# Retention attention computed in parts of 64 tokens, with all its matmuls in quarters of the TensorE array

## The diff under test

Each chunk of 128 tokens is handled as two parts of 64. Each part has its own 64 x 64 scores for a head and its own keys x values, and a second state, `state_mid`, stands between the parts. All four kinds of matmul then use 64 rows and 64 columns of the array and stream 64 columns. Keys x values moves from `attn_out` into `attn_scores`, so its operands and the scaled values are waited for there. In `attn_out` a step semaphore lies between the first and the later writers of each quarter. VectorE masks all scores in one instruction and makes `state_mid` behind it; ScalarE decays the state at an earlier place, also once for chunk 0 of a batch. Both layouts of the keys come in one load, and the values, the keys and the queries are loaded in another order, the first chunk of a later batch earlier.

```diff
@@ -113,19 +115,21 @@
         Z = XOP + 7 * 2 * SEQ * 4
         q_cols = sb("q_cols", Z, [P, 2, D])
-        k_cols_sb = sb("k_cols", Z + 4096, [P, D])
-        k_rows_sb = sb("k_rows", Z + 6144, [P, 2, D])
-        t_raw = sb("t_raw", Z + 10240, [P, 3, 2, TB])
-        probs = sb("probs", Z + 19456, [P, 2, PAIRS, CHUNK])
+        keys_1 = sb("keys", Z + 4096, [P, 2, D])
+        v_rows = sb("v_rows", Z + 8192, [P, 2, D])
+        t_raw = sb("t_raw", Z + 12288, [P, 3, 2, TB])
+        probs = sb("probs", Z + 21504, [P, 2, PAIRS, PART])
         state = sb("state", Z + 23552, [P, PAIRS, HD])
-        consts = sb("consts", Z + 25600, [P, HEADS + CHUNK + PAIRS + PAIRS * CHUNK])
+        state_mid = sb("state_mid", Z + 24576, [P, PAIRS, HD])
+        consts = sb("consts", Z + 25600, [P, HEADS + PART + PAIRS + PAIRS * CHUNK])
         x_raw = sb("x_raw", Z + 28224, [P, 4, 2, TB])
         u_buf = sb("u_buf", Z + 40512, [P, 2, TB])
         g_buf = sb("g_buf", Z + 43584, [P, 2, 3, TB])
         g_last = sb("g_last", Z + 52800, [P, TB])
-        k_cols_2 = sb("k_cols_2", Z + 40512, [P, D])
-        k_rows_2 = sb("k_rows_2", Z + 43584, [P, 2, D])
+        keys_2 = sb("keys_2", Z + 40512, [P, 2, D])
         fold_sb = sb("fold_sb", Z + 48192, [P, 2, D])
         half = sb("half", Z + 54848, [P, 2])
         unit_stage = sb("unit_stage", Z + 24576, [P, UNIT_OPS, 256])
...
@@ -297,19 +303,18 @@
             return (a + r) % 2
-        def y_of(a, r):
+        def y_of(a, r, u):
             o = out_place(a, r)
-            return ps[HD * o:HD * o + HD, Y + r, a // 2 * CHUNK:(a // 2 + 1) * CHUNK]
-
-        def kv_of(a, r):
-            return ps[HD * r:HD * r + HD, KV, 2 * CHUNK + a * HD:2 * CHUNK + (a + 1) * HD]
-
-        def k_cols(n):
-            return k_cols_2[:, :] if n < CPB and n % 2 else k_cols_sb[:, :]
-
-        def kv_rows(n):
-            return k_rows_2[:, :, :] if n < CPB and n % 2 else k_rows_sb[:, :, :]
+            at = r * CHUNK + a // 2 * PART
+            return ps[HD * o:HD * o + HD, Y + u, at:at + PART]
+        def kv_of(a, r, u):
+            return ps[HD * r:HD * r + HD, Y + u, 2 * CHUNK + a * HD:2 * CHUNK + (a + 1) * HD]
+        def keys(n):
+            return keys_2 if n < CPB and n % 2 else keys_1
         def second_place(n):
@@ -350,29 +355,27 @@
                 else:
                     sp.dma_start(out2_at((out2_raw, w3_raw), j, LO), w_out2_d[j]).then_inc(weights_loaded[j], 16)
-            def load_k_cols(n):
+            def load_keys(n):
                 place, turn = second_place(n)
                 if n >= 2:
                     sp.wait_ge(scores_done, n - 1 if n < CPB or n == CPB else n)
-                sp.dma_start(k_cols(n), chunks_d[n, :, 1, :]).then_inc(k_loaded[place], 16)
+                sp.dma_start(keys(n)[:, :, :], chunks_d[n, :, 1:3, :]).then_inc(k_loaded[place], 16)
             def load_q(n):
                 if n >= 2:
                     sp.wait_ge(attn_done, n - 1)
                 sp.dma_start(q_cols[:, n % 2, :], chunks_d[n, :, 0, :]).then_inc(q_loaded[n % 2], 16)
-            def load_kv(n):
-
-                place, turn = second_place(n)
+            def load_v(n):
                 if n >= 2:
-                    sp.wait_ge(attn_done, n - 1 if n < CPB or n == CPB else n)
-                sp.dma_start(kv_rows(n), chunks_d[n, :, 2:4, :]).then_inc(kv_loaded[place], 16)
+                    sp.wait_ge(attn_done, n - 1)
+                sp.dma_start(v_rows[:, n % 2, :], chunks_d[n, :, 3, :]).then_inc(v_loaded[n % 2], 16)
             def load_chunk(n):
-                load_k_cols(n)
+                load_v(n)
+                load_keys(n)
                 load_q(n)
-                load_kv(n)
             def load_unit(unit):
                 if UP_UNIT + 6 <= unit < DOWN_UNIT:
...
@@ -494,9 +498,12 @@
                                  ).then_inc(weights_loaded[STAGED_UNIT % 8], 16)
                 if LAST - 6 <= n:
                     load_unit(DOWN_UNIT + n - (LAST - 6))
-                if more and q == 0:
-                    load_chunk(CPB * (b + 1))
+                if more and 1 <= q < CPB:
+                    load_v(chunk + 1)
+                    load_q(chunk + 1)
                 if more and q == QUADS - 1:
+                    if b < BATCH - 2:
+                        load_chunk(CPB * (b + 2))
                     store_g(C12, n - 1)
                     store_g(C21, n - 1)
                     store_g(C11, n)
@@ -508,19 +515,15 @@
                         store_g(C21, n - 2)
                         store_g(C11, n - 1)
                         if more:
-                            load_k_cols(chunk + 1)
-                            load_q(chunk + 1)
+                            load_keys(chunk + 1)
                         store_g(C22, n - 1)
                     if n > 0:
                         store_g(C12, n - 1)
+                    if more and (1 if b == 0 else 2) <= q < CPB:
+                        load_keys(chunk + 1)
                     store_g(C11, n)
-                    if more and (1 if b == 0 else 2) <= q < CPB:
-                        load_k_cols(chunk + 1)
-                        load_q(chunk + 1)
                     if n > 0:
                         store_g(C21, n - 1)
-                    if more and 1 <= q < CPB:
-                        load_kv(chunk + 1)
                     store_g(C22, n)
                 if LAST - 5 <= n < LAST - 1:
@@ -601,48 +604,81 @@
         @block.tensor
         def _(pe):
             def attn_scores(n):
                 before = n - 1
                 parity = n % 2
                 place, turn = second_place(n)
-                pe.wait_ge(q_loaded[parity], 16 * (n // 2 + 1))
                 pe.wait_ge(k_loaded[place], 16 * (turn + 1))
+                pe.wait_ge(v_scaled, n + 1)
                 if n > 0:
                     pe.wait_ge(y_scaled, n)
+                    pe.wait_ge(mid_ready, n)
                     if before % CPB < CPB - 1:
                         pe.wait_ge(state_added, (CPB - 1) * (before // CPB) + before % CPB + 1)
                 for a in range(PAIRS):
-                    for h in range(2):
-                        rows = slice(HD * h, HD * h + HD)
-                        last = nc.tensor.matmul(ps[:, Y + h, a * P:(a + 1) * P],
-                                                k_cols(n)[rows, a * P:(a + 1) * P],
-                                                q_cols[rows, parity, a * P:(a + 1) * P],
-                                                start=True, stop=True)
+                    for u in range(1 if n % CPB == CPB - 1 else 2):
+                        rows = slice(PART * u, PART * u + PART)
+                        for r in range(2):
+                            head = slice(head_of(a, r) * HD, (head_of(a, r) + 1) * HD)
+                            nc.tensor.matmul(kv_of(a, r, u), keys(n)[rows, 1, head], v_rows[rows, parity, head],
+                                             start=True, stop=True)
+                pe.wait_ge(q_loaded[parity], 16 * (n // 2 + 1))
+                for a in range(PAIRS):
+                    for r in range(2):
+                        rows = slice(HD * r, HD * r + HD)
+                        for u in range(2):
+                            tokens = slice(a * CHUNK + u * PART, a * CHUNK + (u + 1) * PART)
+                            last = nc.tensor.matmul(ps[PART * u:PART * u + PART, Y + r, a * PART:(a + 1) * PART],
+                                                    keys(n)[rows, 0, tokens], q_cols[rows, parity, tokens],
+                                                    start=True, stop=True)
                 last.then_inc(scores_done, 1)
             def attn_out(n):
                 parity = n % 2
                 in_batch = n % CPB
                 pe.wait_ge(probs_ready, n + 1)
-                pe.wait_ge(v_scaled, n + 1)
-                if in_batch > 1:
-                    pe.wait_ge(state_decayed, (CPB - 2) * (n // CPB) + in_batch - 1)
-
-                heads = [(a, (a + i) % 2) for a in range(PAIRS) for i in range(2)]
+                pe.wait_ge(mid_ready, n + 1)
                 if in_batch > 0:
-                    for a, r in heads:
-                        rows = slice(HD * r, HD * r + HD)
-                        nc.tensor.matmul(y_of(a, r), state[rows, a, :], q_cols[rows, parity, a * P:(a + 1) * P],
-                                         start=(a < 2), stop=False, skip_group_check=True)
-                if in_batch < CPB - 1:
-                    for a, r in heads:
-                        head = slice(head_of(a, r) * HD, (head_of(a, r) + 1) * HD)
-                        nc.tensor.matmul(kv_of(a, r), kv_rows(n)[:, 0, head], kv_rows(n)[:, 1, head],
-                                         start=(in_batch == 0 and a == 0), stop=True, skip_group_check=True)
-                for a, r in heads:
+                    pe.wait_ge(state_decayed, (CPB - 1) * (n // CPB) + in_batch)
```

(105 more changed lines are left out.)

## The program it belongs to

```python
gamma = 1.0 - 2.0 ** (-5.0 - np.arange(H))            # one decay per head
for t in range(S):                                     # B=4, H=8, S=768, D=64
    state = gamma * state + k[:, :, t] (outer) v[:, :, t]
    y[:, :, t] = (q[:, :, t] @ state) / sqrt(D)
x = y as [B*S, H*D]                                    # 3072 x 512
h = x @ w_in                                           # 512 -> 2048
x1 = piecewise_gate(h) @ w_out                         # 2048 -> 512
out = ((x1 @ w1) * (x1 @ w2)) @ w3 @ w_out2            # 512 -> 1024 -> 1024 -> 512
```

## Where the time went without the edit

| what | value |
| --- | --- |
| median of 3 runs | 961.6 us (960.78 to 964.24) |
| the profiled execution, its time and its span | 961.97 us, 960.2 us |
| PE busy, matmuls | 950.8 us (99%), 6322 |
| DVE busy | 680.3 us (71%) |
| ACT busy | 519.4 us (54%) |
| the products of the expert layers (L683, L754) | 830.3 us of PE |
| attention groups L616, L634, L639, L644 | 27.9 + 13.3 + 13.7 + 25.3 us of PE |
| DVE busy from 279.20 to 283.50 us | 3.85 of 4.30 us |
| granted TensorE clock | 1.00 of full speed |

### One profiled run, no edit

One profiled execution on the slowest core, in us unless ns is written; L12 is line 12 of the kernel. 1 busy time (PEld: TensorE's weight loads), 2 busy tenths in 40 slices (PEclk: granted clock), 3 DMA queues, 4 the chain that ended last, 5 costly groups with the idle time before them and its releaser, 6 DMA issues.

```text
span 960.2 us, 16381 instructions
## 1 busy us (share of the span) xinstructions
PE 950.8 (99%) x6322; PEld 914.1 (95%) x6322; DVE 680.3 (71%) x947; ACT 519.4 (54%) x840; POOL 134.2 (14%) x140
## 2 busy tenths in 40 slices
PE   9999999999999999999999999999999999999998
PEld 7779999999999998999999999999999999999998
DVE  5687768567658658998769598877455464698874
ACT  4456768668767889644444444535123142455453
POOL 1544100000100343000000021630000003200000
PEclk9999999999999999999999999999999999999999
DMA  9835444543543585353352623531221115445331
GB/s 339 272 138 201 157 169 148 191 157 126 188 167 107 181 283 164 125 203 127 107 206 84 230 93 139 175 123 59 83 91 58 50 55 174 156 165 198 133 114 66
DMA packets 78637, 144.01 MB, mean 150 GB/s; under 512 B 7520, under 2 KB 47200, under 8 KB 78560
## 3 DMA queue, kind: packets, MB, share of 16 engines
q1 hardware_dynamic: 76752, 140.61, 42.4%
q10 hardware_dynamic: 1808, 2.36, 0.7%
HBM read 90.51 MB, written 52.43 MB: 149 GB/s over the span
## 4 chain that ended last, share of the span: by engine, by line
PE 88%; DVE 6%; DMA 3%; issue 1%; ACT 1%; SPq 0%; ACTq 0%; DVEq 0%
PE ps L683 46%; PE ps L754 32%; PE ps L671 3%; PE ps L616 3%; PE ps L644 2%; DVE x_parts L1387 2%; DMA g_scratch<-g_buf 1%; DVE weights L1271 1%; PE ps L639 1%; DMA w_raw<-in_w 1%; PE ps L634 1%; DVE raw L1366 1%; DVE weights L1277 0%; DMA g_scratch<-g_last 0%; PE ps L657 0%
## 5 line engine op out<-in xcount | busy, mean ns | idle before, releaser
L683 PE MATMUL ps<-x_parts,weights 128*128 128x384 f32 x2688 | 478.6, 336 | 2.1 <-DVE g_buf L1339 1.3
L683 PEld LDWEIGHTS ps<-x_parts,weights 128*128 128x128 f32 x2688 | 463.9, 188 | 10.3 <-issue 3.8
L754 PE MATMUL ps<-x_parts,weights 128*128 128x384 f32 x2016 | 351.7, 334 | 2.2 <-DVE x_parts L1387 1.9
L754 PEld LDWEIGHTS ps<-x_parts,weights 128*128 128x128 f32 x2016 | 349.2, 188 | 4.4 <-DVE x_parts L1387 2.7
L957 ACT CAST x_parts<-raw 128x768 fp32r<-128x768 f32 x168 | 139.9, 838 | 159.8 <-PE ps L754 137.6
L1387 DVE TENSOR_TENSOR x_parts<-raw,x_parts 128x768 fp32r<-128x768 f32 x168 | 161.4, 964 | 58.7 <-ACT x_parts L957 58.2
L1014 ACT COPY p_buf<-ps 128x384 f32<-128x384 f32 x96 | 46.2, 481 | 139.8 <-PE ps L683 139.8
L1449 DVE TENSOR_TENSOR p_buf<-ps,p_buf 128x384 f32<-128x384 f32 x96 | 53.2, 554 | 84.4 <-PE ps L683 84.4
L1366 DVE TENSOR_TENSOR raw<-raw 128x768 f32<-128x768 f32 x96 | 91.8, 958 | 0.8
L1206 POOL TENSOR_TENSOR raw_regions<-raw_regions 128x256 f32<-128x256 f32 x25 | 24.8, 993 | 448.2 <-DMA raw_regions<-in_w_up 217.1
L1339 DVE TENSOR_TENSOR g_buf<-ps,g_buf 128x384 f32<-128x384 f32 x96 | 52.4, 555 | 48.0 <-PE ps L683 47.8
(11 more groups left out here) (74 smaller groups left out, 621.1 us busy)
## 6 DMA issues: line engine op xcount, KB each, us to landing
raw<-g_scratch SPq DMA_DIRECT2D x64, 384.0 KB, 4.5
g_scratch<-g_buf SPq DMA_DIRECT2D x96, 192.0 KB, 1.9
k_rows<-in_chunks SPq DMA_DIRECT2D x24, 512.0 KB, 4.3
p_scratch<-p_buf SPq DMA_DIRECT2D x64, 192.0 KB, 1.9
raw<-p_scratch SPq DMA_DIRECT2D x32, 384.0 KB, 4.8
raw_regions<-in_w_up SPq DMA_DIRECT2D x14, 512.0 KB, 4.7
k_cols<-in_chunks SPq DMA_DIRECT2D x24, 256.0 KB, 3.9
q_cols<-in_chunks SPq DMA_DIRECT2D x24, 256.0 KB, 4.0
```

The source lines that it names most:

```text
L683: last = nc.tensor.matmul(ps[:, bank, 0:TB], weights[:, region, op, w, kc * P:(kc + 1) * P], x_parts[:, slot, x, kc * TB:(kc + 1) * TB], s ...
L754: last = nc.tensor.matmul(ps[:, lo + mp, 0:TB], weights[:, region, op, w, mp * P:(mp + 1) * P], x_parts[:, slot, x, jj * TB:(jj + 1) * TB] ...
```

## Timing with the edit

The kernel needs nearly the same time, 0.41% less.

The changed kernel takes 958.37 us (median of 7 runs, 957.02 to 960.86) against 961.83 us before: ratio 0.9959, 95% interval 0.9948 to 0.997. It is 0.4% faster, about a third of the forecast. The profiled execution took 960.86 us, the slowest of the seven, with a span of 959.0 us; it is read here for where time goes, not for the size of the difference.

A forecast was written before the change was run, and what follows sets the result against it. TensorE was taken to bound the kernel where the change acts. Per chunk 3.17 - 2.2 - 0.25 = 0.7 us saved, eighteen chunks giving 12 us and six little, so 950 us, range 941 to 964.

The forecast's parts named there:

- TensorE bounds the kernel there, so attention costs what its matmuls hold TensorE: During the first expert layer, groups follow without waiting for another engine; attention's matmuls hold TensorE 3.17 us per chunk.
- 17 ns for one quarter-array instruction of 64 columns, 0.25 us for the step wait, 0.7 us saved per chunk: Per attention chunk, 128 quarter-array instructions take 2.2 us, plus 0.25 us step wait, against 3.17 us today.
- The predicted 2.45 us: Both attention parts of one chunk after the change: 2.2 us for 128 instructions plus 0.25 us step wait.
- Eighteen chunks give 12 us: Eighteen attention chunks lie among the dense products; at 0.7 us saved each they give 12 us.
- The six chunks of the opening stage give little: In the opening stage the chain runs through a weight load of 6.65 us, so six chunks gain little.
- VectorE stays off the path: VectorE loses half its probability work, gains a state sum, and stays off the path though busy 3.85 of 4.30 us.
- A slower outcome, with the quarters held to one load after another at 27 ns: Attention quarters: 3.7 us per chunk, 0.5 us more, kernel about 972 us; chance of slower 0.16.

## Looking back

### Why the prediction was right in the price of a chunk and wrong in the time

**Main cause of the outcome.** The new matmuls save 9 us in the expert layer, and a new wait in the opening stage takes some 6 us of it back. The change moved the key-value products ahead of the scores, and so TensorE now needs the scaled values of a chunk at its first part. For chunk 1 GpSimd had them only at 27.80 us, behind the sums of a weight unit; TensorE stood still for 4.95 us and then ran at a granted clock of 0.50 up to 33.0 us. With those values scaled ahead of the sums and nothing else changed, the kernel took 953.78 us against 963.17 us for the kernel before (0.9897), where the change as made stands at 0.9959. The same exchange in the kernel before gave nothing (1.0002), and the wait alone, put into the kernel before, made that slower (1.0053, 969.03 us). So the cause is shown by runs and not only read from a trace.

**"TensorE bounds the kernel there, so attention costs what its matmuls hold TensorE": right.** Over the two later batches the groups moved by what the matmuls saved: from the end of the first batch to the end of attention the kernel before takes 157.51 us and the changed one 151.35 us.

**"17 ns for one quarter-array instruction of 64 columns, 0.25 us for the step wait, 0.7 us saved per chunk": right.** The first part of a chunk takes 1.09/64 = 17 ns an instruction, the step wait costs 0.23 us, and both parts together take 2.50 us instead of 3.17. The predicted 2.45 us was 0.05 short. What the prediction left open, whether quarters run together or the streams are merely shorter, was tried by turning the loops so that eight instructions in a row use one quarter: 41 ns each and 989.46 us. Shorter streams alone are therefore not the gain; it hangs on the order, and neighbours in different quarters working at once fit that. That order also changes the PSUM bank more often, and the two were not tried apart. The Trainium skill, in TensorEngine Tiling (Array Packing) (Key Properties), says that different tiles can run weight loads and matmuls in parallel; this run agrees.

**"Eighteen chunks give 12 us": mis-sized.** They gave 9.2 us: from one batch's long group to the next the changed kernel takes 222.00 - 146.33 = 75.67 us where it took 221.69 - 142.93 = 78.76, and the next batch takes 75.68 instead of 78.75; three batches save 3 x 3.08 us. The 0.7 us were read at an inner chunk. In the changed kernel the second part of a batch's first chunk, which had no state products before, takes 171.05 - 169.68 = 1.37 us where it took 167.77 - 166.28 = 1.49, a gain of 0.12. The second part of the last chunk, which had no key-value products, takes 1.40 instead of 1.62, a gain of 0.22. Three batches give 3 x (4 x 0.67 + 0.12 + 0.22) = 9.1 us.

**"The six chunks of the opening stage give little": the step that failed.** It was right that they gain little: with the values of chunk 1 scaled first, the expert layer's first long group starts at 75.17 us against 75.58 before, since loads and VectorE's weight work end last there. But it counted only a gain and put no price on the moved operand. The changed kernel ends the first batch at 146.33 us and, with the stop taken away, at 139.88: the term was a loss of 6.45 us, not about 0. The rows to see it were in the profile before: the scores of chunk 1 started at 23.31 us, and GpSimd scaled their values at 25.18 to 26.23. That alone is a stop of 2.9 us. It became 4.95 because TensorE arrived 0.37 us earlier and the values came 1.57 us later (the weight unit ahead of them on GpSimd began at 23.91 us instead of 22.30). The slow clock added 2.3 us: the stretch from chunk 1's first products to its second part took 34.24 - 27.89 = 6.35 us, against 26.91 - 22.88 = 4.03 without the stop. Together that is a lag of 7.3 us at 34.24 us and 6.7 at the end of the first 54 products, so on balance nothing was added behind it, the pause of the loads included.

**"VectorE stays off the path": right in the expert layer.** From 79 to 300 us TensorE waits for VectorE nowhere in the changed kernel. In the opening stage its attention matmuls wait for VectorE three times, 0.90 to 1.18 us each, where the kernel before had one wait of 0.50 us.

**A slower outcome, with the quarters held to one load after another at 27 ns: did not happen.** The quarters as ordered took 17 ns an instruction. Only with one quarter used in a row did the instructions cost more than the 27 ns of this rival, 41 ns each.

**Smaller loss, not isolated.** Between the end of attention and the down stage the changed kernel's lead fell from 2.76 to 1.10 us. The chain there runs through a 4.54 us load of down weights, and VectorE's preparation of the down stage follows. With the values scaled first the lead fell only from 9.21 to 8.85 us, and the chain did not pass through that load. This profiled execution was the slowest of the seven, 2.5 us above the median, and the median's gain of 3.5 us is more than the 1.10 us left here; the loss may belong to that execution alone. What decides was not tried.

### What to carry to other kernels

When a change moves an operation ahead, list what it reads and find in the old profile when each operand became ready, on the slow side engines too: a date later than the new start is a stop, and here it ate two thirds of the gain. Take the price of a repeated block from its first and last instance as well as from a middle one. When small matmuls are packed into quarters of the array, order them so that neighbours differ in quarter; the same 64 instructions took 1.09 or 2.62 us by their order alone.

### What the hardware showed that was not expected

- With eight fp32 instructions in a row in one quarter (64 rows, 64 columns, 64 streamed), each took 41 ns, more than the 32 ns of the kernel before's instructions with 128 rows and the same 64 columns and 64 streamed. The latter changed the column half at every other matmul, so the two differ in order as well as in height.
- After a stop of 4.95 us the granted clock was 0.50 from 27.9 to 33.0 us. The first part of the chunk took 29.81 - 27.89 = 1.92 us instead of 1.09, so the stop cost more than its own length: 7.3 us at the next part of the chunk (34.24 us, against 26.91 with the values scaled first). A stop of 2.71 us, in the kernel before with the wait alone, was enough: the granted clock behind it was 0.50 from 27.9 to 31.0 us. The Trainium skill, in TensorE: Matmul & The Clock Gate (What's actually happening), gives 1.2 GHz as TensorE's clock when idle or cold; the trace agrees with 0.50 of full speed.
- A change of array shape ahead of a chunk's first or second part left 0.25 us without a weight load in both kernels; the one from quarters to full-height products in the kernel before left 0.17 us. The Trainium skill, in TensorEngine Tiling (Array Packing) (Key Properties), says that changing the tiling mode drains TensorE; the trace agrees and puts the number on it.
